# A tile turned into another bank, VectorE's order remade, and parts of weights made a unit sooner

### Which function is being tuned?

```python
# attention: B=2, H=8, S=576, D=64, each row keeps its 32 largest scores
scores = scale * q @ k.T
kth = np.partition(scores, -32, axis=-1)[..., -32:-31]
attn = softmax(np.where(scores >= kth, scores, -1e9))
x = (attn @ v)                       # as 1152 tokens x 512
# block 1: d_ff 2048
h = x @ w_in
y = (np.maximum(h, 0) + alpha * np.minimum(h, 0)) @ w_out
# block 2: d_ff 1536
out = ((y @ w_a) * (y @ w_b)) @ w_o
```

### Which lines change?

Six things change together.

- The last tile of x is turned into PSUM bank 1 instead of the bank that `up` uses, with semaphores of its own, and ahead of both halves of a `down` instead of between them.
- VectorE's list from there to unit 2 is reordered: slopes and low parts of g come sooner relative to the sums and low parts of y, the low parts of q for f=0 are split around a slope, and `mix(1)` comes directly after `lo_of_q(2)`.
- The first four output tiles are copied out of PSUM by ScalarE (after `hi_of_y(1, 7)`) instead of VectorE.
- The low parts of q are made one unit sooner for every f from 3 (units 4, 6, 7, then 2f-3 instead of 5, 7, 8, then 2f-2).
- The high parts for f=3 are made after unit 4 instead of unit 5.
- The first load of weights waits for the turned tile by its new semaphore.

```diff
-Q_HI_AT = {5: 3, 6: 4, 7: 5} | {2 * f - 3: f for f in range(6, FC2)}
-Q_LO_AT = {5: 3, 7: 4, 8: 5} | {2 * f - 2: f for f in range(6, FC2)}
+Q_HI_AT = {4: 3, 6: 4, 7: 5} | {2 * f - 3: f for f in range(6, FC2)}
+Q_LO_AT = {4: 3, 6: 4, 7: 5} | {2 * f - 3: f for f in range(6, FC2)}
...
+FIRST_OUT = 4
...
-            sp.wait_ge(u_full, turn_use(TILES - 1) + 1)
+            sp.wait_ge(late_x_turned, 1)
             load_raw(0)
...
             def evict_x_turn(tile):
-                src = ps[:, U, :].rearrange("p (a n) -> p a n", a=DC)
-                act.wait_ge(u_full, turn_use(tile) + 1)
+                late = tile == TILES - 1
+                src = ps[:, LATE_X if late else U, :].rearrange("p (a n) -> p a n", a=DC)
+                if late:
+                    act.wait_ge(late_x_turned, 1)
+                else:
+                    act.wait_ge(u_full, turn_use(tile) + 1)
...
+            def keep_out(t):
+                act.wait_ge(o_full, t + 1)
+                if t == 0:
+                    act.wait_ge(ylo_done[0], 7)
+                nc.scalar.activation(o_sb[:, t, :], ps[:, GT + t % 2, :], ACT.Copy).then_inc(o_added, 1)
...
             hi_of_y(1, 6)
             hi_of_y(1, 7)
+            for t in range(FIRST_OUT):
+                keep_out(t)
...
             slope_and_sum(BY_DVE)
+            slope_and_sum(LAST_UP)
+            lo_of_x(TILES - 1)
             sum_of_y(0, 2)
             sum_of_y(0, 1)
-            slope_and_sum(LAST_UP)
-            lo_of_x(TILES - 1)
+            lo_of_g(LAST_UP)
             sum_of_y(0, 5)
-            lo_of_g(LAST_UP)
             sum_of_y(0, 6)
+            slope_and_sum(LAST_UP + 1)
             sum_of_y(0, 7)
             lo_of_y(0, 3)
             lo_of_y(0, 4)
-            slope_and_sum(LAST_UP + 1)
             lo_of_y(0, 2)
+            lo_of_g(LAST_UP + 1)
             lo_of_y(0, 1)
-            lo_of_g(LAST_UP + 1)
+            slope_and_sum(LAST_UP + 2)
             lo_of_y(0, 5)
-            slope_and_sum(LAST_UP + 2)
             lo_of_y(0, 6)
+            lo_of_g(LAST_UP + 2)
             lo_of_y(0, 7)
-            lo_of_g(LAST_UP + 2)
             slope_and_sum(LAST_UP + 3)
-            lo_of_q(0)
             lo_of_g(LAST_UP + 3)
+            lo_of_q_pure(0)
             slope_and_sum(LAST_SEQ)
+            lo_of_q_sums(0)
+            lo_of_g(LAST_SEQ)
             sum_of_y(1, 5)
-            lo_of_g(LAST_SEQ)
             lo_of_q(1)
             lo_of_y(1, 3)
             mix(0)
             lo_of_q(2)
+            mix(1)
             lo_of_y(1, 5)
             sum_of_y(1, 2)
             sum_of_y(1, 1)
-            mix(1)
             lo_of_wo(0)
             lo_of_wo(1)
             lo_of_y(1, 4)
             lo_of_y(1, 2)
             lo_of_y(1, 1)
             mix(2)
-            add_out(0, 0)
             lo_of_y(1, 6)
-            add_out(0, 1)
             lo_of_y(1, 7)
-            add_out(0, 2)
-            add_out(0, 3)
...
-            down_half(LAST_UP - 1, 0)
             turn_x(TILES - 1)
-            down_half(LAST_UP - 1, 1)
+            down(LAST_UP - 1)
             turn_g(LAST_UP)
             up(LAST_UP + 1)
             down(LAST_UP)
```

More of the change, by code:

```diff
@@ L218, in attention_ffn @@
         u_free = sem("u_free")
+        late_x_turned = sem("late_x_turned")
+        late_x_out = sem("late_x_out")
         xlo_done = sem("xlo_done")
@@ L311, in up_use @@
         def up_use(seq):
-            return (1 + QUADS) * (seq // QUADS) + 1 + seq % QUADS
+            return (1 + QUADS) * (seq // QUADS) + 1 + seq % QUADS - (1 if seq // QUADS == TILES - 1 else 0)
         def parts_for(seq):
@@ L359, in attention_ffn @@
         LATE_BANK = {EARLY: 0, EARLY + 1: GT}
+        LATE_X = 1
         Y_TILES = (slice(0, 4), slice(4, EARLY))
@@ L719, in evict_x_turn @@
                 nc.scalar.activation(xT_hi, src, ACT.Copy)
-                nc.scalar.activation(ytok[:, :].rearrange("p (a n) -> p a n", a=DC), src, ACT.Copy).then_inc(u_free, 1)
+                nc.scalar.activation(ytok[:, :].rearrange("p (a n) -> p a n", a=DC), src, ACT.Copy)\
+                  .then_inc(late_x_out if late else u_free, 1)
             def halves_of_h(seq):
@@ L1096, in add_out @@
                 if g == 0:
-                    dve.wait_ge(ylo_done[0 if t < 4 else 1], 7)
+                    dve.wait_ge(ylo_done[1], 7)
+                    if t == FIRST_OUT:
+                        dve.wait_ge(o_added, FIRST_OUT)
                     nc.vector.tensor_copy(o_sb[:, t, :], ps[:, GT + n % 2, :]).then_inc(o_added, 1)
@@ L1120, in lo_of_x @@
             def lo_of_x(tile):
-                dve.wait_ge(u_free, turn_use(tile) + 1)
+                dve.wait_ge(late_x_out, 1)
                 nc.vector.tensor_tensor(xT_lo, ytok[:, :].rearrange("p (a n) -> p a n", a=DC), xT_hi.bitcast(f32),
@@ L1271, in turn_x @@
                 pe.wait_ge(x_done, tile + 1)
-                if tile:
+                late = tile == TILES - 1
+                if late:
+                    pe.wait_ge(copied, 2 * len(DIRECT_PAIRS))
+                elif tile:
                     pe.wait_ge(u_free, turn_use(tile))
@@ L1276, in turn_x @@
                 for d in range(DC):
-                    done = nc.tensor.transpose(ps[:, U, d * P:(d + 1) * P],
+                    done = nc.tensor.transpose(ps[:, LATE_X if late else U, d * P:(d + 1) * P],
                                                x_sb[:, (tile + 1) % 2, d * P:(d + 1) * P], ident[:, :])
-                done.then_inc(u_full, 1)
+                done.then_inc(late_x_turned if late else u_full, 1)
             def up(seq):
```

### Where does the old version spend its time?

How to read it: one execution, slowest core, us unless ns; L and a number is a source line. 1 busy time by engine, 2 the same in 40 slices (tenths; PEclk the granted TensorE clock), 3 DMA queues, 4 the chain that set the end, 5 groups by cost and what they waited for, 6 DMA issues and landing times.

```text
span 636.3 us, 11677 instructions
## 1 busy us (share of the span) xinstructions
PE 595.8 (94%) x4332; PEld 492.9 (77%) x4332; DVE 513.2 (81%) x1004; ACT 365.6 (57%) x666; POOL 314.5 (49%) x337
## 2 busy tenths in 40 slices
PE   8686699999999999999998999979998999999997
PEld 6564576676788877887777878779887999999896
DVE  6999999999999999999999227786556656666544
ACT  3899676687887787877676625452441333332220
POOL 0036244428677544545545521863864564657331
PEclk9998799999999999999999999999999999999999
DMA  8999482332223412234231142130021121201003
GB/s 281 359 397 386 148 302 59 102 116 85 61 80 115 142 46 82 69 106 133 80 113 42 38 116 67 66 133 1 0 67 34 34 67 35 66 1 34 2 0 149
DMA packets 32679, 67.07 MB, mean 105 GB/s; under 512 B 2800, under 2 KB 10992, under 8 KB 32496
## 3 DMA queue, kind: packets, MB, share of 16 engines
q1 hardware_dynamic: 32480, 66.27, 31.6%
q10 hardware_dynamic: 144, 0.07, 0.0%
HBM read 52.69 MB, written 13.63 MB: 104 GB/s over the span
## 4 chain that ended last, share of the span: by engine, by line
DVE 56%; PE 35%; issue 4%; POOL 3%; ACT 1%; DMA 1%; SPq 0%; DVEq 0%; POOLq 0%
DVE top L984 26%; DVE work L992 24%; PE ps L1464 6%; PE ps L1465 6%; PE ps L1466 6%; PE ps L1483 4%; PE ps L1484 4%; PE ps L1485 4%; POOL q_sum L609 1%; DVE q_lo L1060 1%; PE ps L1331 1%; DVE top L1008 1%; DMA yT<-y_dram 1%; PE ps L1333 1%; PE ps L1332 1%
## 5 line engine op out<-in xcount | busy, mean ns | idle before, releaser
L984 DVE MAX8 top<-work 128x8 f32<-128x576 f32 x210 | 149.2, 758 | 0.0
L1464 PE MATMUL ps<-y_hi,q_hi 128*128 128x256 f32 (+1 forms) x336 | 100.7, 300 | 7.9 <-DVE q_lo L1060 3.9
L914 ACT ACTIVATE m_sb<-ps 128x256 f32<-128x256 f32 (+1 forms) x72 | 29.2, 410 | 132.5 <-PE ps L1466 132.4
L992 DVE MATCH_REPLACE8 work<-top,work 128x576 f32<-128x576 f32 x140 | 103.7, 753 | 0.0
L1465 PE MATMUL ps<-y_lo,q_hi 128*128 128x256 f32 (+1 forms) x336 | 100.0, 298 | 0.0
L1466 PE MATMUL ps<-y_hi,q_lo 128*128 128x256 f32 (+1 forms) x336 | 100.0, 298 | 0.0
L1464 PEld LDWEIGHTS ps<-y_hi,q_hi 128*128 128x128 f32 x336 | 64.4, 192 | 10.3 <-DVE q_lo L1060 5.2
L685 ACT ACTIVATE p_sb<-s_sb,ends 128x576 f32<-128x576 f32 x72 | 55.9, 779 | 25.6 <-POOL span L516 25.6
L609 POOL TENSOR_TENSOR q_sum<-w_ends 128x256 f32<-128x256 f32 x60 | 57.3, 985 | 20.5 <-PE ps L1333 20.1
L513 POOL TENSOR_SCALAR ends<-top 128x4 f32<-128x4 f32 x36 | 7.1, 197 | 120.7 <-DVE top L984 105.6
L1079 DVE TENSOR_TENSOR m_sb<-ps,m_sb 128x256 f32<-128x256 f32 (+1 forms) x24 | 11.0, 457 | 67.4 <-PE ps L1466 54.2
(11 more groups left out here) (125 smaller groups left out, 1613.6 us busy)
## 6 DMA issues: line engine op xcount, KB each, us to landing
v_sb<-in_v SPq DMA_DIRECT2D x36, 320.0 KB, 2.9
s_dram<-keep_sb SPq DMA_DIRECT2D x16, 576.0 KB, 6.2
s_sb<-s_dram SPq DMA_DIRECT2D x16, 576.0 KB, 4.1
k_sb<-in_kT SPq DMA_DIRECT2D x23, 288.0 KB, 3.1
w_ends<-in_w_ab SPq DMA_DIRECT2D x12, 512.0 KB, 3.5
win_raw<-in_w_in SPq DMA_DIRECT2D x4, 1024.0 KB, 8.6
wout_raw<-in_w_out SPq DMA_DIRECT2D x4, 1024.0 KB, 9.9
wo_sum<-in_w_o SPq DMA_DIRECT2D x12, 256.0 KB, 2.9
```

Source lines behind the costliest of these rows:

```text
L984: largest = nc.vector.max(top32[:, pair.par, c, 8 * r:8 * r + 8], work[:, c, :] if r else s_sb[:, pair.slot, c, :])
L992: nc.vector.match_replace(work[:, c, :], top32[:, pair.par, c, 8 * r:8 * r + 8], work[:, c, :] if r else s_sb[:, pair.slot, c, :], -3.0e38)\
L1464: nc.tensor.matmul(place, w_hi, t_hi, start=opens and k == 0, stop=False, skip_group_check=True)
```

### What were the times without the change?

| | before |
|---|---|
| measured time, median of 3 (lowest, highest) | 638.83 us (638.80, 639.42) |
| profiled execution: time, span | 638.24 us, 636.3 us |
| TensorE matmul busy | 595.8 us, 94% |
| VectorE busy | 513.2 us, 81% |
| ScalarE busy | 365.6 us, 57% |
| GpSimd busy | 314.5 us, 49% |
| granted TensorE clock, whole span | 0.986 |
| TensorE busy and granted clock, 420 to 425 us | 3.69 us, 1.00 |
| TensorE busy and granted clock, 425 to 430 us | 2.41 us, 0.71 |
| TensorE busy and granted clock, 430 to 440 us | 9.96 us, 0.98 |

### Did it help?

Change in run time: -0.71%.

| | before | after |
|---|---|---|
| measured time, median (lowest, highest) | 638.82 us (638.70, 639.42), 4 runs | 634.37 us (634.28, 634.61), 4 runs |
| ratio to before, 95% interval | | 0.9929 [0.9912, 0.9946] |
| profiled execution: time, span | 638.24 us, 636.3 us | 634.36 us, 632.6 us |
| TensorE matmul busy | 595.8 us | 597.0 us |
| VectorE busy | 513.2 us | 509.3 us |

The kernel became 4.45 us (0.7%) faster. The forecast was 2.1 us (636.7 us; its own terms add up to 2.0 us, or 636.8). The measured time lies just inside the stated range, whose lower end was 634.3 us.

What follows compares the result with a forecast made beforehand. TensorE was taken to bound the kernel where the change acts. Waits that go less those that come, 2.3 + 3.9 - 0.7 - 3.5 = 2.0, gave about 636.7 us from 638.83, with 634.3 to 639.0 us holding it 8 times in 10.

Steps and rivals of the forecast that it cites:

- the last tile no longer waits for the slope: Before unit 0, TensorE's 1.5 us wait for the slope goes; with small waits near it, about 2.3 us gained.
- the wait for the mix of unit 1 goes only in name: In unit 2, the 3.9 us wait becomes one for ScalarE's copies at product 5; no gain, some 0.7 us given back.
- the high part for f=3 makes a new wait in unit 5: ScalarE's copies of unit 5 begin near 456.2; TensorE newly waits about 3.2 us, plus 0.3 by the clock.
- parts of weights made a unit sooner end the waits of 0.9 us and 3.0 us for q_lo, about 3.9 us together: TensorE's waits for VectorE's q_lo, 0.9 us [rows 1] and 3.0 us [rows 2], end: about 3.9 us gained.
- The strongest case for the other side: Clock falls at both ScalarE waits and VectorE delays output copies behind unit 5: about 640.3 us; slower by over 0.2%: 0.14.
- The case for a much larger gain: GpSimd's sums come early enough that unit 5 never waits: about 633.5 us; no chance of its own given.

### Why was the prediction right in direction and too small?

**The measured outcome and its main cause.** The kernel is 4.45 us faster (638.82 to 634.37 us, ratio 0.9929 [0.9912, 0.9946]) because the low parts of the weights' sums for f from 4 on are made one unit sooner. In the trace of the whole change this gives 4.23 us between the end of unit 6 and the end. With that table alone moved and all else as before, TensorE gained the same 4.23 us there, and the kernel took 635.40 us beside 639.83 us of the kernel before (0.9917 [0.9890, 0.9945]). The rest of the change nearly cancels. The other bank and the new order alone gave 0.9959, and these with the low parts sooner gave 0.9878, which is about the two ratios multiplied; making the parts for f=3 sooner as well brought it back to 0.9929.

**Right: the last tile no longer waits for the slope.** The forecast gave 2.3 us for this and the small waits near it; TensorE was 2.16 us further ahead at the first product of unit 0.

**Right: the wait for the mix of unit 1 goes only in name.** The forecast was a wait for ScalarE's copies at product 5 instead, a fall of the clock, and 0.7 us given back. It was 0.84 and 2.27 us of waiting, a granted clock of 0.50 from 425 to 430 us (0.71 before), and 0.90 us given back up to unit 3. Two runs show the cause. With VectorE's mix put back behind the sums, the 3.9 us wait returned and the ratio to before stayed, 0.9923 against 0.9929. With ScalarE's copies put ahead of the high parts of y instead, the kernel took 631.95 us (0.9878 [0.9863, 0.9893]), beside 634.66 us for the kernel after on the same chip.

**Right in its wait, in its sum by luck: the high part for f=3 makes a new wait in unit 5.** Forecast were 3.2 us of waiting and 0.3 for the clock, less 0.9 for the wait at unit 6 that goes: 2.6 us net. The wait was 3.15 us; from unit 3 to the output tiles after unit 6 the net loss was 2.59 us (2.11 us ahead to 0.48 behind). That the two agree is in part luck. The clock cost 1.6 us and not 0.3: the 24 matmuls from the wait to the end of unit 5 started within 5.01 us, against 3.37 us for the same ones before, at a granted clock of 0.66 from 454 to 459 us. Against that, small gaps at the output tiles went too, which the forecast left out (0.42 and 0.21 us by name, the rest at the restarts). With both parts for f=3 put back the kernel took 632.35 us (0.9878 [0.9854, 0.9903]), and TensorE's units 3 to 5 lasted as long as before.

**Wrong in size: "parts of weights made a unit sooner end the waits of 0.9 us and 3.0 us for q_lo, about 3.9 us together".** Behind unit 6 that step counted only the two waits that the profile names, 2.18 us at unit 8 and 0.82 at unit 21, 3.0 us. The term measured 4.23 us. The missing 1.2 us are mostly three small delays of about 0.35 us at the first output tiles after units 11, 15 and 19, which no wait in the summary names. In the kernel before, VectorE's low parts ran in the same unit as GpSimd's sums for the next f, and both read SBUF. Its timeline around unit 10, GpSimd first and VectorE second:

```profile
505.65 5.78 POOL L609 TENSOR_TENSOR q_sum<-w_ends 128x256 f32<-128x256 f32 x5
511.40 0.87 POOL L616 TENSOR_TENSOR m_sb<-m_sb 128x320 f32<-128x320 f32 x1
...
513.26 1.32 POOL L625 TENSOR_TENSOR g_lo<-g_f,g_hi 128x512 fp32r<-128x512 f32 x1
```

```profile
508.16 0.68 DVE L1056 TENSOR_TENSOR q_lo<-w_ends,q_hi 128x512 fp32r<-128x512 f32 x1
...
509.36 1.48 DVE L1060 TENSOR_TENSOR q_lo<-q_sum,q_hi 128x1280 fp32r<-128x1280 f32 x1
```

and GpSimd's timeline of the same stretch after, where the low parts had been made in unit 9:

```profile
504.20 3.99 POOL L613 TENSOR_TENSOR q_sum<-w_ends 128x256 f32<-128x256 f32 x5
509.12 0.88 POOL L620 TENSOR_TENSOR m_sb<-m_sb 128x320 f32<-128x320 f32 x1 [0.94 <-ACT m_sb L923]
...
510.99 1.30 POOL L629 TENSOR_TENSOR g_lo<-g_f,g_hi 128x512 fp32r<-128x512 f32 x1
```

The five sums shrank from 5.78 to 3.99 us. The first of the five took 0.74 us before, and the last, which ran beside the low part of 1.48 us, took 2.04 us:

```profile
505.65 0.74 POOL L609 TENSOR_TENSOR q_sum<-w_ends 128x256 f32<-128x256 f32 x1
...
509.40 2.04 POOL L609 TENSOR_TENSOR q_sum<-w_ends 128x256 f32<-128x256 f32 x1
```

In the kernel after GpSimd then waited 0.94 us for ScalarE instead of being late for it, so its differences, the mix, and the low part of g that the next output tile needs all came sooner. Before, that low part ended at 514.58 us and the first output tile after unit 11 began at 514.68; after, it ended at 512.29, and the output tile followed the last product without a gap. The run with only the low parts sooner has 3.99 us there too, the run with only the new order 5.78 us: the position of the low parts decides it. It works the other way too: after unit 6 the low parts now run beside the sums, these take 5.80 us instead of 3.98, and TensorE loses 0.30 us at the output tiles after unit 7, which the 4.23 us already contain. The Trainium skill (GPSIMD Engine Reference, 1. Specifications) says that GpSimd's path to SBUF is shared with VectorE, and that it is contended when VectorE's instruction has two SBUF inputs. The low part is such an instruction, and this trace agrees with 5.78 against 3.99 us.

**Wrong by omission: the start.** The forecast took the first 375 us as unchanged. The profile of the kernel after was 0.85 us ahead at 375 us, nearly all of it (0.81) since VectorE's first search, 5.43 against 6.24 us; a second profile of the same kernel gave 5.69 us. Five variants of it or of the kernel before began at 6.14 to 6.24 us. The change touches no instruction ahead of that point, and the cause stays open. These terms, 0.85 + 2.16 - 0.90 - 2.59 + 4.23, make the 3.75 us by which TensorE is ahead in the profiled executions. The medians differ by 4.45 us; 0.6 us of the difference is that the profiled execution of before took 638.24 us, less than its median.

**The strongest case for the other side** was that both new waits behind ScalarE let the clock fall for some 3 us each and that VectorE, held in unit 4, delays the outputs: 640.3 us. Both clocks did fall, for about 6 us at unit 2 and 4 us at unit 5, and the kernel still gained, since the term behind unit 6 was larger than all of it. The delay of outputs did not come: no output tile after unit 5 waited. The case for a much larger gain, 633.5 us, was that unit 5 never waits; it waited 3.15 us.

### What carries over to other kernels?

When a wait ends on one engine, follow the next instruction of every other in-order engine that feeds the same consumer: here the mix came 3 us sooner and was worth nothing while ScalarE's copies stood behind work that waited for VectorE (the old place of the mix with the new order of ScalarE wasn't tried). When an instruction of VectorE is moved, look at what GpSimd does under it before and after, for the length of GpSimd's work is part of the price or of the gain. A high part put ahead of its own sum in time blocks everything behind it in the list; ask for each moved instruction whether its input is ready where it now stands.

### What did the runs show of the hardware?

- The same idle time does not always make the clock fall. 2.18 us of waiting ahead of unit 8 left the granted clock at 1.00 in the kernel before and brought it to 0.66 over 5 us in the run with the new order alone, where unit 8 lasted 1.5 us longer. The 3.15 us in unit 5 brought it to 0.66 from 454 to 459 us in the kernel after; in the run with ScalarE's copies first, the same 3.15 us left it at full. At the stretches of half clock the matmuls of 256 columns began 0.21 us apart instead of 0.12. The Trainium skill (TensorE: Matmul & The Clock Gate, What's actually happening) knows two levels, 1.2 and 2.4 GHz; this trace agrees, with granted clocks of 0.50 in each microsecond from 425 to 430 us and 1.00 from 431 us on.
- GpSimd's five sums of weights take from 3.53 us to over 6 us in these traces, and in block 2 the length goes with what VectorE does meanwhile; the cleanest pair is 3.99 against 5.78 us. In that stretch VectorE's low part of 128x1280 took 1.48 us beside GpSimd's sums (509.36 us, before) and 1.48 us without them (516.36 us, after), so GpSimd alone paid; earlier, at 410.98 us, the same operation took 2.02 us.
- The first scores were ready 0.5 to 0.8 us sooner in both profiles of the kernel after than in the six other programs, without a difference in the instructions ahead of them.
